# A mixture-of-experts loop whose last pair of blocks is written out, without the look-ahead product, and with filler transposes behind it

### What is the reference?

```
def _moe_ref(x, modality_id, w_gate, modality_bias, w1, w2):
    logits = x @ w_gate + modality_bias[modality_id]
    e_idx = np.argmax(logits, axis=1)
    ...
    for e in range(E):                       # E = 8
        mask = e_idx == e
        h = np.maximum(x[mask] @ w1[e], 0.0)        # 512 -> 1024
        out[mask] = gate_w[mask, None] * (h @ w2[e])  # 1024 -> 512
    return out

def _moe2_ref(x, w_gate, w1, w2):
    P = ...                                  # 8 rounds of row and column scaling of exp(x @ w_gate)
    for e in range(E):
        out += P[:, e:e + 1] * (np.maximum(x @ w1[e], 0.0) @ w2[e])
    return out
```

### Which lines change?

The loop of each engine (VectorE, ScalarE, GpSimd and TensorE) ends one pair earlier, at `last_pair`, and the last pair stands behind it, written out. In it TensorE makes neither the input transposes of blocks behind the pair nor product 1 of such a block; 14 filler transposes of the identity stand ahead of its last product 2, and 90 behind it. The gathers, roundings and splits that belonged to the left-out work go too, and the final waits of GpSimd are lower by those counts. The table on the chip has one more entry, `TAB_L`, the number of the last block. On ScalarE and VectorE the split of an expert's weights for the second block of the last pair also goes.

More of the change, by code:

```diff
@@ L134, in attention_moe_moe @@
         credit = take("credit", [PART, 4])
-        tab_f = take("tab_f", [PART, 58])
-        tab = take("tab", [PART, 58], i32)
+        tab_f = take("tab_f", [PART, 59])
+        tab = take("tab", [PART, 59], i32)
         dest_f = take("dest_f", [PART, TILES])
@@ L153, in attention_moe_moe @@
         X2_TILES = ((4, 5, 6), (7, 8, 9), (10, 11), ())
-        TAB_P, TAB_X, TAB_U, TAB_T, TAB_M = 0, 24, 48, 56, 57
+        TAB_P, TAB_X, TAB_U, TAB_T, TAB_M, TAB_L = 0, 24, 48, 56, 57, 58
         assert cursor[0] <= 12 * KB, cursor[0]
@@ L690, in _, with scatter_y @@
             gather_x(2, 0, 1)
-            with pool.Fori(0, PAIRS) as i:
-                with pool.If(i * 2 < total):
+            pairs = pool.snap((total + 1) >> 1, min_val=TILES // 2, max_val=PAIRS)
+            last_block = pool.value_load(tab[0:1, TAB_L:TAB_L + 1], min_val=TILES - 1, max_val=MAXB - 1)
+            last_pair = pool.snap(last_block >> 1, min_val=TILES // 2 - 1, max_val=PAIRS - 1)
+            def scatter_y(i, c, count):
+                pool.wait_ge(y_copied, i * 2 + (c + 1))
+                pool.wait_ge(y_buffer_free[1 - c], i * 16 + (16 + 16 * c))
+                tokens_of(idx_y[:, c:c + 1], i * 2 + c, count)
+                pool.indirect_dma_start(out=y_rows_dram,
+                                        out_offset=bass.IndirectOffsetOnAxis(ap=idx_y[:, c:c + 1], axis=0),
+                                        in_=y_blk[:, c, :], in_offset=None).then_inc(y_buffer_free[c], 16)
+            with pool.Fori(0, PAIRS - 1) as i:
+                with pool.If(i < last_pair):
                     for c in range(2):
@@ L696, in _ @@
                         gather_x(i * 2 + (c + 3), 1 - c, i * 4 + (2 * c + 2))
[L698 to L707, removed]
+                        scatter_y(i, c, i * 4 + (2 * c + 3))
+            for c in range(2):
+                scatter_y(last_pair, c, last_pair * 4 + (c + 2))
             pool.wait_ge(block_done, pairs * 2)
[L709 to L712, removed]
+            pool.wait_ge(hid_done, pairs * 2)
+            pool.wait_ge(xT_split, pairs * 2)
+            pool.wait_ge(xr_loaded[0], pairs * 16 + 16)
+            pool.wait_ge(xr_loaded[1], pairs * 16)
             pool.wait_ge(y_buffer_free[0], pairs * 16 + 16)
@@ L885, in _, with hT_round @@
             act.wait_ge(w_split, 4)
-            with act.Fori(0, PAIRS) as i:
-                with act.If(i * 2 < total):
+            last_block = act.value_load(tab[0:1, TAB_L:TAB_L + 1], min_val=TILES - 1, max_val=MAXB - 1)
+            last_pair = act.snap(last_block >> 1, min_val=TILES // 2 - 1, max_val=PAIRS - 1)
+            def hT_round(i, c):
+                act.wait_ge(hT_done, i * 2 + (c + 1))
+                act.activation(hT_hi[:, :], banks(2, 2), ACT.Copy).then_inc(hT_rounded, 1)
@@ new lines, in round_chunks @@
+            def round_chunks(i, c, n0):
+                before_x = act.value_load(tab[0:1, bass.ds(i * 2 + (TAB_P + c), 1)], min_val=0, max_val=E)
+                next_x = act.value_load(tab[0:1, bass.ds(i * 2 + (TAB_P + c + 1), 1)], min_val=0, max_val=E)
+                with act.If(next_x > before_x):
+                    with act.If(experts > next_x):
+                        slot = act.snap((next_x & 1) * (2 * WSZ), min_val=0, max_val=2 * WSZ)
+                        for n in (n0, n0 + 1):
+                            act.wait_ge(stage_loaded[n], before_x * 16 + 16)
+                            act.activation(wsplit[:, bass.ds(slot + n * CH, CH)], stage[:, n, :],
+                                           ACT.Copy).then_inc(w_hi, 1)
@@ L888, in _ @@
+            with act.Fori(0, PAIRS - 1) as i:
+                with act.If(i < last_pair):
                     for c in range(2):
-                        act.wait_ge(hT_done, i * 2 + (c + 1))
-                        act.activation(hT_hi[:, :], banks(2, 2), ACT.Copy).then_inc(hT_rounded, 1)
+                        hT_round(i, c)
                         x_round(c, i * 2 + (c + 3))
-                        before_x = act.value_load(tab[0:1, bass.ds(i * 2 + (TAB_P + c), 1)], min_val=0, max_val=E)
@@ L895, in _ @@
[L895 to L905, removed]
@@ L907, in _ @@
-                        round_chunks(0)
-                        hidden(i * 2 + (c + 2))
-                        round_chunks(2)
+                        round_chunks(i, c, 0)
+                        hidden(i * 2 + (c + 2))
+                        round_chunks(i, c, 2)
[4 more added lines that the diff above has]
+            hT_round(last_pair, 1)
             def w1_round(e, p):
@@ L1381, in _, with hT_rest @@
             link(dve.tensor_tensor(slot_gate[:, :], ps[:, 5, 24:48], slot_gate[:, :], ALU.add))
-            with dve.Fori(0, PAIRS) as i:
-                with dve.If(i * 2 < total):
+            last_block = dve.value_load(tab[0:1, TAB_L:TAB_L + 1], min_val=TILES - 1, max_val=MAXB - 1)
+            last_pair = dve.snap(last_block >> 1, min_val=TILES // 2 - 1, max_val=PAIRS - 1)
+            def hT_rest(i, c):
+                dve.wait_ge(hT_rounded, i * 2 + (c + 1))
+                dve.tensor_tensor(hT_lo[:, :], banks(2, 2), hT_hi[:, :], ALU.subtract).then_inc(hT_split, 1)
@@ new lines, in split_next @@
+            def split_next(i, c):
+                before_x = dve.value_load(tab[0:1, bass.ds(i * 2 + (TAB_P + c), 1)], min_val=0, max_val=E)
+                next_x = dve.value_load(tab[0:1, bass.ds(i * 2 + (TAB_P + c + 1), 1)], min_val=0, max_val=E)
+                with dve.If(next_x > before_x):
+                    with dve.If(experts > next_x):
+                        slot = dve.snap((next_x & 1) * (2 * WSZ), min_val=0, max_val=2 * WSZ)
+                        for n in range(4):
+                            dve.wait_ge(w_hi, next_x * 4 + (n + 1))
+                            dve.tensor_tensor(wsplit[:, bass.ds(slot + (WSZ + n * CH), CH)], stage[:, n, :],
+                                              wsplit[:, bass.ds(slot + n * CH, CH)], ALU.subtract) \
+                               .then_inc(w_split, 1)
@@ L1385, in _, with y_evacuate @@
+            def y_evacuate(i, c):
+                dve.wait_ge(block_done, i * 2 + (c + 1))
+                dve.wait_ge(y_buffer_free[c], i * 16 + 16)
+                dve.tensor_scalar(y_blk[:, c, :], ps[:, 4 + c, :], slot_gate[:, bass.ds(i * 2 + c, 1)], None,
+                                  ALU.mult).then_inc(y_copied, 1)
+            with dve.Fori(0, PAIRS - 1) as i:
+                with dve.If(i < last_pair):
                     for c in range(2):
-                        dve.wait_ge(hT_rounded, i * 2 + (c + 1))
@@ L1387, in _ @@
-                        dve.tensor_tensor(hT_lo[:, :], banks(2, 2), hT_hi[:, :], ALU.subtract).then_inc(hT_split, 1)
+                        hT_rest(i, c)
                         x_lo(c, i * 2 + (c + 3))
[L1390 to L1405, removed]
+                        split_next(i, c)
[3 more added lines that the diff above has]
+            y_evacuate(last_pair, 0)
```

### What did one profiled run look like?

How to read it: one execution, slowest core, us unless ns; L and a number is a source line. 1 busy time by engine, 2 the same in 40 slices (tenths; PEclk the granted TensorE clock), 3 DMA queues, 4 the chain that set the end, 5 groups by cost and what they waited for, 6 DMA issues and landing times.

```text
span 1412.9 us, 21627 instructions
## 1 busy us (share of the span) xinstructions
PE 1374.8 (97%) x7463; PEld 1223.6 (87%) x7464; DVE 714.5 (51%) x1326; ACT 452.6 (32%) x870; POOL 417.6 (30%) x635
## 2 busy tenths in 40 slices
PE   8999989999689999999999999999999999999999
PEld 7999678888588788889998888999888899998888
DVE  7887572242364644444554444455444445544444
ACT  4888431242243342222232222223222222322121
POOL 2121022222430514324150532415052241505320
PEclk9999999999889999999999999999999999999999
DMA  5441353121300110101011110101100010111001
GB/s 109 90 114 54 136 200 113 45 74 45 141 30 16 41 35 31 30 31 30 31 42 45 31 30 30 30 30 42 43 34 30 30 30 30 34 47 38 30 30 59
DMA packets 95805, 74.38 MB, mean 53 GB/s; under 512 B 43408, under 2 KB 76176, under 8 KB 95760
## 3 DMA queue, kind: packets, MB, share of 16 engines
q1 hardware_dynamic: 90144, 65.35, 15.0%
q0 software_dynamic: 2576, 8.39, 1.7%
q10 hardware_dynamic: 3040, 0.06, 0.1%
HBM read 63.30 MB, written 10.49 MB: 52 GB/s over the span
## 4 chain that ended last, share of the span: by engine, by line
PE 91%; DVE 5%; DMA 1%; issue 1%; POOL 1%; ACT 1%; SPq 0%; POOLq 0%; DVEq 0%; ACTq 0%
PE ps L2007 36%; PE ps L1982 32%; PE ps L1850 6%; PE ps L1872 5%; PE ps L1667 2%; PE ps L1626 1%; PE ps L1596 1%; PE ps L1859 1%; PE ps L1784 1%; PE ps L1609 1%; PE ps L1661 1%; PE ps L1581 1%; PE ps L1915 1%; DMA v_all<-in_v_dram 1%; PE ps L1830 1%
## 5 line engine op out<-in xcount | busy, mean ns | idle before, releaser
L1982 PE MATMUL ps<-x_hi,w_hi 128*128 128x384 f32 x896 | 301.9, 337 | 4.7 <-DVE x_lo L1424 3.8
L1506 DVE SCALAR_TENSOR_TENSOR acc<-ps,mix,acc 128x512 f32<-128x512 f32 x180 | 135.1, 751 | 329.2 <-PE ps L2007 329.2
L1982 PE MATMUL ps<-x_hi,w_lo 128*128 128x384 f32 x896 | 300.8, 336 | 0.0
L1982 PE MATMUL ps<-x_lo,w_hi 128*128 128x384 f32 x896 | 300.7, 336 | 0.0
L2007 PE MATMUL ps<-w_hi,h_hi 128*128 128x512 f32 x768 | 300.0, 391 | 0.0
L2007 PE MATMUL ps<-w_hi,h_lo 128*128 128x512 f32 x768 | 299.7, 390 | 0.0
L2007 PE MATMUL ps<-w_lo,h_hi 128*128 128x512 f32 x768 | 299.5, 390 | 0.0
L734 POOL TENSOR_TENSOR w_lo<-w_raw,w_hi 128x256 fp32r<-128x256 f32 x224 | 159.0, 745 | 90.3 <-ACT w_hi L919 90.3
L1982 PEld LDWEIGHTS ps<-x_hi,w_hi 128*128 128x128 f32 x896 | 169.1, 189 | 7.5 <-DVE x_lo L1424 4.2
L2007 PEld LDWEIGHTS ps<-w_hi,h_hi 128*128 128x128 f32 x768 | 144.2, 188 | 32.9 <-DVE h_lo L1466 5.0
L2007 PEld LDWEIGHTS ps<-w_hi,h_lo 128*128 128x128 f32 x768 | 144.1, 188 | 30.5
(11 more groups left out here) (280 smaller groups left out, 1796.9 us busy)
## 6 DMA issues: line engine op xcount, KB each, us to landing
w_raw<-in_moe_w_dram SPq DMA_DIRECT2D x64, 256.0 KB, 2.9
w_raw<-in_moe_w_dram SPq DMA_DIRECT2D x16, 1024.0 KB, 5.3
stage<-in_moe_w_dram SPq DMA_DIRECT2D x8, 1024.0 KB, 7.8
first_raw<-in_moe_w_dram SPq DMA_DIRECT2D x4, 1024.0 KB, 8.4
q_raw<-in_q_dram SPq DMA_DIRECT2D x12, 256.0 KB, 3.3
k_raw<-in_k_dram SPq DMA_DIRECT2D x12, 256.0 KB, 4.2
v_all<-in_v_dram SPq DMA_DIRECT2D x12, 256.0 KB, 4.6
x_rows_dram<-x_rows SPq DMA_DIRECT2D x12, 256.0 KB, 3.7
```

Of the source, the lines that this page charges most:

```text
L1506: dve.scalar_tensor_tensor(out=acc[:, m, :], in0=ps[:, 4 + t % 3, :], scalar=mix_flat[:, bass.ds(e + m * (E + 1), 1)], in1=acc[:, m, :], o ...
L1982: last = pe.matmul(ps[:, bank, 0:CT], w_part[:, j, w, ks], x_part[:, x, k, cols], start=(opens and k == 0 and n == 0), stop=(k == 1 and n ...
```

### How long did it take before?

| what | value |
| --- | --- |
| time, median of 3 runs | 1416.26 us (1414.23 to 1416.57) |
| the profiled execution's own time | 1414.62 us |
| its span in the profile | 1412.9 us |
| TensorE busy | 1374.8 us (97%) |
| VectorE, ScalarE, GpSimd busy | 714.5, 452.6, 417.6 us |
| loop over the blocks, 340 to 350 us | TensorE busy 10.00 of 10 us, granted clock 1.00 |
| transition, 370 to 380 us | TensorE busy 0.00 of 10 us, granted clock 0.73 |
| transition, 380 to 390 us | TensorE busy 6.28 of 10 us, granted clock 0.67 |
| transition, 390 to 400 us | TensorE busy 6.19 of 10 us, granted clock 0.50 |
| second layer, 410 to 420 us | TensorE busy 10.00 of 10 us, granted clock 1.00 |

### What happened to the run time?

Change in run time: -0.21%.

The changed kernel took 1411.18 us against 1414.52 us before (medians of seven runs each): a ratio of 0.9979, with a 95% interval of 0.9969 to 0.9988. That is 3.0 us by the ratio and 3.3 us by the medians. The forecast was 1411.3 us, a saving of 5.0 us counted from 1416.26 us, the median of the three runs known by then. The profiled execution took 1411.96 us.

What follows compares the result with a forecast made beforehand. The prediction took a single chain to bound the kernel: TensorE in the block loop, then everything hanging on the last block's result. Unused work 3.8 us plus clock 1.2 us gave 5.0 us saved: 1411.3 us, range 1408.3 to 1413.5.

Steps and rivals of the forecast that it cites:

- The unused work: TensorE's last pair: dropping the unused product 1 saves 3.4 us, dropping four input transposes some 0.4 us; together 3.8 us.
- The short fillers: Ahead of the last product 2 on TensorE: the fourteen fillers fit into the wait; no saving of their own was counted.
- The clock: Start of the second layer: the 90 fillers keep TensorE's clock up, counted at about 1.2 us of a possible 4.4.
- The saving passes on whole: Behind the last block: GpSimd's release and TensorE's first transposes of the second layer all move 3.8 us forward.
- The warning of the other side: Behind the last product 2: 90 fillers at low clock last 20 us, delaying first transposes 9 us: 1419 us; slower 0.03.

### Why was the prediction right on the direction and some 2 us too high on the saving?

**Main cause.** The kernel became faster because TensorE no longer makes the input transposes and the product 1 that nobody reads in the last pair. Both lay on the chain to the last scatter, ahead of which nothing of the second layer can start. With that work alone put back (in place of the 14 fillers), and the 90 fillers kept, the kernel took 1414.98 us, a ratio of 1.0008 to the kernel before (0.9999 to 1.0017), against 0.9979 (0.9969 to 0.9988) with the change: 0.29%, or 4.1 us. The shorter work of the other engines was still in place there, so it brings no gain by itself.

**The time was hit by luck.** The forecast time of 1411.3 us lies 0.1 us from the measured 1411.18 us, but two errors cancel in it. It counts from 1416.26 us, the median of three runs, and seven runs gave 1414.52 us, 1.7 us less. And it takes off 5.0 us, where 3.3 us by the medians and 3.0 us by the ratio were saved.

**The unused work: right.** The prediction counted 3.4 us for the product, as product 2 would start when the low half of the transposed rows is ready, and 0.4 us for four transposes of inputs: 3.8 us. In the traces the half pass ahead shrank from 12.25 to 11.78 us, by 0.47, and the stretch from the last transposes of hidden rows to the release of the loads from 17.27 to 14.22 us, by 3.05. Together 3.5 us. The missing 0.3 us are where TensorE picks up: product 2 started 0.34 us after the low half was ready (359.66 against 358.09 + 1.23).

**The short fillers: they keep 1.6 us of the gain in the trace, which the prediction didn't say.** It only held that the 14 fillers fit into the wait. With neither them nor the 90, TensorE stood idle for 2.67 us, the clock fell to the low level, product 2 took 7.36 instead of 5.74 us, and the kernel came to a ratio of 0.9988 (0.9979 to 0.9997) instead of 0.9979 (0.9971 to 0.9988) on the same chip. The whole time doesn't fully resolve this, and no kernel lacked the 14 alone; without the 90 alone the ratio was 0.9979.

**The clock: the step that failed.** The prediction gave the 90 fillers 1.2 us of a possible 4.4, by a clock held up for the start of the second layer. They filled the idle stretch as foreseen (9.99 us, granted clock 1.00 from 370 to 380 us), and the first two groups of transposes ran fast, but those had slack. VectorE turns to the first split only behind its third combination. Behind the second group TensorE waited again, the granted clock was 0.61 from 380 to 390 us and 0.50 from 393 to 399 us, the third group took 3.23 us as before, and the first product started at 0.32 us a matmul as before. With the 90 fillers taken out the ratio was 0.9979 all the same. That a gain of theirs was only used up by the fetch of their code (below) finds no support: written as a small loop, without that fetch, they gave 1410.52 us against 1410.37 us with none of the 90, on the same chip. So no gain of theirs is seen. The times alone would not exclude 1.2 us (intervals of 0.9964 to 0.9983 and 0.9969 to 0.9989); the traces do not show where it could come from, as the first product began at 0.32 us a matmul with and without the 90. The prediction had named the gaps of 3 to 4 us that let the clock fall again, and still counted a quarter of the sum. What counts in these traces is the clock at the start of the long product: with 18 fillers in the gap right ahead of it, and 14 in an earlier one, that product ran at 0.17 us a matmul from the start, 2.5 us less passed from its start to the end (1013.98 against 1016.46), and the kernel took 1408.37 us (ratio 0.9956, 0.9943 to 0.9970).

**"The saving passes on whole": wrong by 1.6 us in the traces.** The release came 4.10 us earlier in the profile and the first product only 2.51 us (393.74 against 396.25). The difference arises between the release and the second combination: 5.85 us before, 7.51 us after, and 7.25 us in a second trace of the changed kernel. In that stretch a packet of 16 KB on instruction queue q8 now stands among the loads of the rows, as the DMA queues of 374 to 375 us show (queue, packets, MB, share of the 16 engines):

```profile
q1 hardware_dynamic: 147, 0.28, 77.0%
q8 instruction: 1, 0.02, 9.0%
```

A share of 9.0% of 16 engines in one microsecond is a packet that took 1.4 us of one engine's time. The loads moved 310 GB/s from 2 to 7 us behind the release, against 355 GB/s before:

```profile
372.00:377.00 5.00, 3.83 (x36) 3.59 (x35) 2.02 (x4) 1.80 (x2) 3.01 (x5) 1.00 0.93 310
```

All three traces with the 90 fillers written out behind the shortened pair had this packet there, 4.0 to 4.5 us behind the release, and 7.1 to 7.5 us in the stretch. The kernels with the 90 in a loop of ten, without the 90, and without any filler had none there and took 5.9 to 6.2 us. With the unused work put back the packet came ahead of the loads, and the stretch was 5.78 us. So the delay goes with the place of the fetch, and the longer code of the fillers set that place. The chains of work that ended last show where the time goes. The second combination is released by the third of the twelve loads. It took 5.17, 5.54 and 5.47 us from its issue to its landing in the three traces with the packet, and 3.99 to 4.52 us in the four variants without it among the loads. In the first trace of the changed kernel another 0.6 to 0.7 us come from SyncE, which issues the loads: its third issue took 1.14 us where it took 0.43 to 0.56 us in the others, and why is not known (start us, us, what):

```profile
371.25 1.14 SPq L555
...
372.42 5.17 DMA y_rows<-y_rows_dram
```

Here are the same load and its issue with the 90 fillers as a loop:

```profile
371.84 0.44 SPq L555
372.32 4.23 DMA y_rows<-y_rows_dram
```

The Trainium skill, page "Runtime: NRT & Kernel Launch", section "Instruction fetch mechanics", says that an engine's sequencer fetches its next 16 KiB block of code by a DMA queue of its own while it runs, at a cost that is mostly hidden. The traces agree on the block's size (26 packets of 0.43 MB in all on that queue before); TensorE itself didn't wait for it (its 90 fillers ran through in 9.99 us), but the loads did. How one packet on one of 16 engines holds all of them back isn't shown. Nor does the whole time resolve the cost: fillers in a loop gave 0.9973 (0.9964 to 0.9983), written out 0.9979 (0.9969 to 0.9988). And where the unused work was put back and the packet lay ahead of the loads, the trace gives 3.45 us lost up to the release and 2.17 us won back behind it, while the whole time was 4.1 us longer.

**The sum of the two profiled executions.** Start of the pair 0.58 us earlier, half pass ahead 0.47, last half pass to release 3.05, release to first product 1.59 later, the rest 0.19 earlier: 2.70 us, the difference of the spans (1412.9 and 1410.2). The 0.58 us lie ahead of the last pair and within what two executions of one kernel differ by. Two executions of the changed kernel itself differed by 2.09 us at that place (344.18 and 346.27), with a granted clock of 0.94 and 0.88 from 187 to 215 us, where the loop begins. The kernel before had 0.88 there too and still started the pair at 344.76, so this clock alone doesn't settle the difference.

**The warning of the other side.** The prediction named 90 fillers at the low clock, 20 us long, as the way to a slower kernel. They followed product 2 at once, ran at 0.11 us each and ended 1.2 us ahead of the first transposes. (The prediction's sum for it, 9 us less about 5 on top of 1416.3 us, gives 1420 us and not the 1419 us stated.)

### What carries over to other kernels?

Look-ahead work of the last pass is free only where the engine would have waited anyway; where the next stage hangs on the last result, its whole length less the wait that it covered is to be had, and a few fillers may have to take its place if it also kept the clock up. Fillers paid here in the gap directly ahead of work on the chain, and not in a longer gap further ahead: check the granted clock at the start of that work, not in the gap that they fill. Written-out fillers are code, and their fetch can fall into transfers that the chain is waiting for; where it does, a small loop does the same work.

### What was not expected of the hardware?

- An idle time of 2.67 us on TensorE, after a loop that had kept it busy at full clock, was followed by a fall to the low level (granted clock 0.60 from 360 to 364 us) that cost 1.6 us in 24 matmuls, in one trace. An idle time of 1.14 us, with 14 transposes ahead of it, was not (granted clock 1.00 from 359 to 363 us).
- One 16 KB instruction packet among 3 MB of row loads went with a second combination that came 1.3 to 1.7 us later behind the release than in the kernel before, in three traces of three.
- The third group of transposes, which is the same operations everywhere, took 3.23 and 3.12 us in two traces of the changed kernel, but 1.73 us without the 90 fillers and 2.43 us without any. In the kernel before, which has no fillers there either, it took 3.23 us. Whether the missing fillers or chance shortened it is not shown.
